# Delta-rule attention, mixture of experts and gated layer on one core: loads in another order, x ahead of the experts

**Profiler page.** The page is one execution under the profiler, slowest core; times in us unless marked ns, Lnnn a source line. Parts: engine busy times, 40 slices in busy tenths (PEclk is TensorE's granted clock), DMA queues, the critical chain, the costliest instruction groups (busy, mean ns, idle before and its releaser), DMA issues. The chain is left out here.

```text
span 1769.5 us, 41899 instructions
## 1 busy us (share of the span) xinstructions
PE 1703.5 (96%) x18182; PEld 1519.3 (86%) x18182; DVE 628.1 (35%) x1169; ACT 441.6 (25%) x852; POOL 205.6 (12%) x309
## 2 busy tenths in 40 slices
PE   5999999999997799999999999999989999999999
PEld 4788888888887689999999999999978888888887
DVE  3765566566553223222222222222244222222222
ACT  2333333333331121221112111111133222222222
POOL 2532223122121030030002100000000000000000
PEclk9999999899889899999999999999999999999999
DMA  8044333333323634112122112112012000000000
GB/s 153 4 90 109 77 89 91 78 90 97 72 57 99 242 124 166 48 36 71 36 107 71 36 36 98 36 36 71 0 62 73 19 0 19 18 0 18 0 19 18
DMA packets 171757, 113.68 MB, mean 64 GB/s; under 512 B 82224, under 2 KB 151216, under 8 KB 171600
## 3 DMA queue, kind: packets, MB, share of 16 engines
q1 hardware_dynamic: 171600, 111.33, 21.6%
HBM read 92.44 MB, written 18.87 MB: 63 GB/s over the span
## 5 line engine op out<-in xcount | busy, mean ns | idle before, releaser
L1171 DVE SCALAR_TENSOR_TENSOR hl<-ebank,hh 128x512 fp32r<-128x512 f32 x168 | 116.2, 692 | 505.1 <-ACT hh L1136 505.1
L1136 ACT ACTIVATE hh<-ebank 128x512 fp32r<-128x512 f32 x168 | 100.3, 597 | 581.0 <-PE ebank L1200 581.0
L1198 PE MATMUL ebank<-w2l,hh 128*128 128x384 f32 x672 | 226.3, 337 | 2.1 <-DVE hl L1171 2.1
L1200 PE MATMUL ebank<-w2h,hh 128*128 128x384 f32 x672 | 226.2, 337 | 0.0
L1199 PE MATMUL ebank<-w2h,hl 128*128 128x384 f32 x672 | 225.5, 336 | 0.0
L1198 PE MATMUL ebank<-xl,w1h 128*128 128x512 f32 x504 | 196.9, 391 | 9.3 <-DMA xl<-x_lo 9.3
L1200 PE MATMUL ebank<-xh,w1h 128*128 128x512 f32 x504 | 199.7, 396 | 0.0
L1199 PE MATMUL ebank<-xh,w1l 128*128 128x512 f32 x504 | 199.4, 396 | 0.0
L1198 PEld LDWEIGHTS ebank<-w2l,hh 128*128 128x128 f32 x672 | 126.2, 188 | 9.9 <-DVE hl L1171 2.9
L1199 PEld LDWEIGHTS ebank<-w2h,hl 128*128 128x128 f32 x672 | 126.1, 188 | 5.8
L1200 PEld LDWEIGHTS ebank<-w2h,hh 128*128 128x128 f32 x672 | 126.0, 188 | 0.0
(11 more groups left out here) (160 smaller groups left out, 2951.9 us busy)
## 6 DMA issues: line engine op xcount, KB each, us to landing
xh<-x_hi SPq DMA_DIRECT2D x24, 768.0 KB, 4.3
xl<-x_lo SPq DMA_DIRECT2D x24, 768.0 KB, 5.8
brep<-in_beta SPq DMA_DIRECT2D x24, 256.0 KB, 5.3
k_raw<-in_k SPq DMA_DIRECT2D x12, 384.0 KB, 4.4
v_raw<-in_v SPq DMA_DIRECT2D x12, 384.0 KB, 6.2
q<-in_q SPq DMA_DIRECT2D x12, 384.0 KB, 5.7
x_hi<-yhi SPq DMA_DIRECT2D x48, 96.0 KB, 2.1
x_lo<-ylo SPq DMA_DIRECT2D x48, 96.0 KB, 2.5
```

The costliest lines, as they stand in the source:

```text
L1136: nc.scalar.activation(hs[i][0][:, :], bank[i][:, :], ACT.Relu).then_inc(hh_done, 1)
L1171: nc.vector.scalar_tensor_tensor(out=hs[i][1][:, :], in0=bank[i][:, :], scalar=0.0, in1=hs[i][0][:, :].bitcast(F32), op0=ALU.max, op1=ALU. ...
L1198: mm(dst, stat[0], mov[1], start=first, stop=False)
L1200: return mm(dst, stat[0], mov[0], start=False, stop=last)
```

**Timings so far.**

| what | value |
|---|---|
| median of 3 runs | 1774.66 us |
| lowest and highest run | 1774.54, 1788.35 us |
| the profiled execution's own time | 1771.28 us |
| its span, first to last instruction | 1769.5 us |
| TensorE busy | 1703.5 us, 96% |
| DVE, ACT, POOL busy | 628.1, 441.6, 205.6 us |
| mean granted clock of TensorE | 0.978 |

**Task.**

```
for t in range(S):
    y[:, :, t] = einsum('bhd,bhde->bhe', q[:, :, t], state)
    v_old = einsum('bhde,bhd->bhe', state, kt)
    state = state + bt * einsum('bhd,bhe->bhde', kt, vt - v_old)
x = y as (3072, 384)
out = sum over e of p[:, e] * (relu(x @ w1[e]) @ w2[e])      # w1: 4 x 384 x 1024
out = (sigmoid(out @ w_gate) * (out @ w_val)) @ w_out         # w_gate: 384 x 1536
```

**Change tried.** Four things are changed.

First, SP's order in the loop over the windows. SP waits at the start of slot w until the third doubling step (`z2`) of both halves is done (`lz_rdy` at 8w + 6). Then it issues the parts, k, v, b and q, and only then both y stores and `load_x`. In slot 0 the loads used to go out at once, and now wait for `z2` too.

Second, the end of `run`: the recurrence of window 11 comes ahead of most of the half expert's work for window 10. Between the steps of the recurrence stand `up` of f = 0 and 1 and the first part of f = 2; the rest of `up` and all of `down` follow after `y`.

Third, `x_first`, the experts' x buffer 0 (tokens 0 to 511), lies in a tensor `room` that holds `XTf`, `Rf` and `R2` during the attention. SP loads it in the attention stage, after the last `u2`, behind `load_x(NW - 1)` and ahead of the last stores of `part`. The gated layer uses the same buffer for its own x buffer 0.

Fourth, in the experts SP loads chunk 0 of the accumulator first, then x for chunk 1, then the other five chunks; DVE waits at chunk 0 for its own part alone.

```
             for w in range(NW):
                 slot(w, w % 2, lev, rec, pre, moe)
-            moe("weigh", NW - 3, 0)
-            rec("u0", NW - 1, 1, 0)
-            for f in range(KH):
-                moe("down", NW - 3, 1, f)
-            rec("u0", NW - 1, 1, 1)
-            moe("weigh", NW - 3, 1)
-            for f, (step, o) in enumerate((("au_a", 0), ("au_b", 0), ("au_a", 1), ("au_b", 1))):
-                rec(step, NW - 1, 1, o)
-                for part in range(2):
-                    moe("up", NW - 2, f, part)
-                moe("low", NW - 2, f)
-            for t, step in enumerate(("u2", "y")):
-                for o in range(2):
-                    rec(step, NW - 1, 1, o)
-                    for f in range(2):
-                        moe("down", NW - 2, t, 2 * o + f)
-                moe("weigh", NW - 2, t)
+            m = NW - 2
+            moe("weigh", m - 1, 0)
+            for o in range(2):
+                rec("u0", NW - 1, 1, o)
+                for f in range(2 * o, 2 * o + 2):
+                    moe("down", m - 1, 1, f)
+            moe("weigh", m - 1, 1)
+            for o in range(2):
+                rec("au_a", NW - 1, 1, o)
+                moe("up", m, o, 0)
+                rec("au_b", NW - 1, 1, o)
+                moe("up", m, o, 1)
+                moe("low", m, o)
+            rec("u2", NW - 1, 1, 0)
+            moe("up", m, 2, 0)
+            rec("u2", NW - 1, 1, 1)
+            for o in range(2):
+                rec("y", NW - 1, 1, o)
+            moe("up", m, 2, 1)
+            moe("low", m, 2)
+            for part in range(2):
+                moe("up", m, 3, part)
+            moe("low", m, 3)
+            for t in range(2):
+                for f in range(KH):
+                    moe("down", m, t, f)
+                moe("weigh", m, t)
...
                 for w in range(NW):
-                    if w:
-                        store_y(w - 1, 0)
+                    sp.wait_ge(lz_rdy, 8 * w + 6)
                     if 3 <= w:
                         store_part(w - 3, 0)
                         store_part(w - 3, 1)
...
                     if w + 2 < NW:
                         sp.wait_ge(kb_done, 2 * (w + 1))
                         load_b(w + 2)
+                        sp.wait_ge(tq_rdy, 2 * (w + 1))
+                        load_q(w + 2)
                     if w:
+                        store_y(w - 1, 0)
                         store_y(w - 1, 1)
                         load_x(w - 1)
-                    if w + 2 < NW:
-                        sp.wait_ge(tq_rdy, 2 * (w + 1))
-                        load_q(w + 2)
...
                 load_x(NW - 1)
+                sp.wait_ge(u2_rdy, 2 * NW)
+                for dst, src in zip(x_first, (x_hi, x_lo)):
+                    sp.dma_start(dst.bitcast(F32), src.rearrange("(t p) n -> p t n", p=P)[:, :, 0:T])\
+                        .then_inc(x_first_in, 16)
...
-                load_x(0, 0)
-                load_x(1, 1)
                 for c in range(NCK):
                     sp.dma_start(acc[:, TT * c:TT * (c + 1), :], early.part[T * c:T * (c + 1), :]
-                                 .rearrange("(t p) d -> p t d", p=P)).then_inc(acc_in, 16)
+                                 .rearrange("(t p) d -> p t d", p=P)).then_inc(acc_in[c > 0], 16)
+                    if c == 0:
+                        load_x(1, 1)
...
-                        dve.wait_ge(acc_in, 16 * NCK)
+                        dve.wait_ge(acc_in[0], 16)
+                    elif e == 0:
+                        dve.wait_ge(acc_in[1], 16 * (NCK - 1))
...
+        room = ctx.enter_context(nc.sbuf_tensor("room", [P, 2 * H * P + 4 * H * D], F32R))
+        x_first = [room[:, H * D // P * T * i:H * D // P * T * (i + 1)].rearrange("p (t n) -> p t n", n=T)
+                   for i in range(2)]
```

More of the change, by code:

```diff
@@ L65, in past, with delta_rule_attention @@
         eng.wait_ge(semaphore, count)
-def delta_rule_attention(nc, q, k, v, beta, consts, places, x_hi, x_lo, ident, id_in, early):
+def delta_rule_attention(nc, q, k, v, beta, consts, places, x_hi, x_lo, ident, id_in, early, room, x_first, x_first_in):
     B, H, SEQ, D = q.shape
@@ L115, in delta_rule_attention @@
         Y64 = sb("Y64", [P, WH, DP], F16)
-        XTf = sb("XTf", [P, WH, P], F32R)
+        XTf = room[:, 0:WH * P].rearrange("p (h c) -> p h c", c=P)
         S = [sb(f"S{i}", [P, NP, 2, DP]) for i in range(2)]
         R = [[sb(f"R{i}{o}", [P, HH, D]) for o in range(2)] for i in range(2)]
-        Rf = [sb(f"Rf{i}", [P, HH, D], F32R) for i in range(2)]
+        Rf, R2 = ([room[:, WH * P + HH * D * (2 * n + i):WH * P + HH * D * (2 * n + i + 1)]
+                   .rearrange("p (h d) -> p h d", d=D) for i in range(2)] for n in range(2))
         U0 = [sb(f"U0_{i}", [P, HH, D]) for i in range(2)]
-        R2 = [sb(f"R2_{i}", [P, HH, D], F32R) for i in range(2)]
         Uu = [sb(f"Uu{i}", [P, HH, DP]) for i in range(2)]
@@ L1013, in normalize, with experts @@
         dve.wait_ge(p_steps, 4)
-def experts(nc, x_hi, x_lo, w1, w2, early, acc, w1raw, w2raw, w1_in, ahead):
+def experts(nc, x_hi, x_lo, w1, w2, early, acc, w1raw, w2raw, w1_in, x_first, x_first_in, ahead):
     E, D, F = w1.shape
@@ L1034, in experts @@
         w2s = [[sb(f"w2{part}{i}", [P, KF, D], F32R) for part in "hl"] for i in range(2)]
-        xs = [[sb(f"x{part}{i}", [P, KD, T], F32R) for part in "hl"] for i in range(2)]
+        xs = [x_first, [sb(f"x{part}1", [P, KD, T], F32R) for part in "hl"]]
         NHB = 4
@@ L1044, in todo @@
             return KH if e == 0 else KF
-        acc_in = sem("acc_in")
-        x_in = [sem(f"x_in{i}") for i in range(2)]
+        acc_in = [sem(f"acc_in{i}") for i in range(2)]
+        x_in = [x_first_in, sem("x_in1")]
         w2_in = sem("w2_in")
@@ L1244, in _, with gated @@
                             chunk(2 * c2 + (NCK * e + cp), e, cp, c2)
-def gated(nc, acc, ident, w_gate, w_val, w_out, out, raws, load_group, raw_in, id_in):
+def gated(nc, acc, ident, w_gate, w_val, w_out, out, raws, load_group, raw_in, id_in, x_first):
     D, F = w_gate.shape
@@ L1267, in gated @@
         stage = sb("stage", [P, TT, D])
-        xs = [[sb(f"gx{part}{i}", [P, KD, T], F32R) for part in "hl"] for i in range(2)]
+        xs = [x_first, [sb(f"gx{part}1", [P, KD, T], F32R) for part in "hl"]]
         gate = sb("gate", [P, T])
@@ L1499, in build @@
         raw_in = ctx.enter_context(nc.semaphore("raw_in"))
+        room = ctx.enter_context(nc.sbuf_tensor("room", [P, 2 * H * P + 4 * H * D], F32R))
+        x_first = [room[:, H * D // P * T * i:H * D // P * T * (i + 1)].rearrange("p (t n) -> p t n", n=T)
+                   for i in range(2)]
+        x_first_in = ctx.enter_context(nc.semaphore("x_first_in"))
         ident = ctx.enter_context(nc.sbuf_tensor("ident", [P, P], F32))
@@ L1504, in build @@
         delta_rule_attention(nc, ins["q"], ins["k"], ins["v"], ins["beta"], tables, places, x_hi, x_lo,
-                             ident, id_in, early)
+                             ident, id_in, early, room, x_first, x_first_in)
         acc = ctx.enter_context(nc.sbuf_tensor("acc", [P, B * SEQ // P, H * D], F32))
@@ L1518, in build @@
         with nc.sbuf_tensor("w2raw", [P, KF, KD * P], F32) as w2raw:
-            experts(nc, x_hi, x_lo, w1, w2, early, acc, w1raw, w2raw, w1_in,
+            experts(nc, x_hi, x_lo, w1, w2, early, acc, w1raw, w2raw, w1_in, x_first, x_first_in,
                     lambda sp: load_group(sp, 0))
-        gated(nc, acc, ident, w_gate, w_val, w_out, out, raws, load_group, raw_in, id_in)
+        gated(nc, acc, ident, w_gate, w_val, w_out, out, raws, load_group, raw_in, id_in, x_first)
 _INS = ["q", "k", "v", "beta", "moe_domain_probs", "moe_w1", "moe_w2", "moe2_w_gate", "moe2_w_val", "moe2_w_out"]
```

**Effect.** Run time went down by 2.6%.

The changed kernel takes 1732.57 us (median of 4 runs, 1731.70 to 1735.02) against 1776.93 us before (median of 4 runs, one more than in the table of before; 1774.54 to 1788.35): ratio 0.974, 95% interval 0.9695 to 0.9785. It is faster by 44 us between medians, and by 39.4 us between the profiled executions (1771.28 and 1731.90 us). The forecast was 1750 us, with 1743 to 1757 as its own range and 1738 to 1768 as the wide one.

What follows compares the result with a forecast made beforehand. TensorE, busy 96% of the span, was taken as the bound, losing time to waits and its lower clock. Terms -8.7 - 7 + 4 - 3 - 4.6 - 5 = -24.3 us gave 1747.0, forecast 1750 us, range 1743 to 1757 (80%: 1738 to 1768).

Steps and rivals of the forecast that it cites:

- Waits for x: Half expert's first `up` in the attention windows: x lands earlier and all its waits over eight windows go, -8.7 us.
- The clock: Windows 3 to 10: of 14.0 us lost at 1.2 GHz, 11.4 can be won; -7 taken, bounds -11.4 and 0.
- The 2.6 us beside `load_second`: Excess of the window with the stop at 151.50, 2.6 us of lower clock, expected to stay.
- The new place: Bulk loads beside the doubling steps delay instruction packets: 0.4 us a window over ten windows, +4 us, bounds 0 and 44.
- the margin: How late an instruction packet may be in a dense stretch before TensorE stops: 1.3 us at most, 0.8 taken.
- Window 0: First window: the 4.36 us stop goes, the new place costs up to 1.2 us; -3 us, bounds -5.5 and 0.
- End of the attention: Idle TensorE before the last `up` shrinks from 9.41 to about 4.8 us: -4.6 us, bounds -7 and -2.
- Hand-over: Attention to experts: with x in place the first matmul goes at 589.8, not 594.85; -5 us, bounds -7 and -3.
- The sum: All terms together: -24.3 us against the profiled 1771.28 us, so 1747.0; with 3.4 added, 1750 us.
- The 3.4 us added for the median: The median before lay 3.4 us above its profiled execution; the same was added to 1747.0, giving 1750.4.
- Everything works and the new place is free: Rival: all gains come, bulk loads beside the doubling steps cost nothing; -35 us, 1739 us, chance 0.15.

Runs made afterwards that it cites:

- c_wait2: The changed kernel, with x loaded only after the second half of the next window's first block step: 1818.37 us.
- a_order: The kernel before with SP's new order in the window loop alone: 1742.93 us against 1783.45 us, ratio 0.983.
- b_first: The changed kernel with the bulk loads at the first doubling step instead of the third: 1780.22 us.
- e_second: The changed kernel with the bulk loads at the second doubling step instead of the third: 1757.45 us.
- b_early0: The changed kernel, but in window 0 SP issues k, v, beta and q at once, as before: 1736.20 us.

**Why the prediction was wrong.**

- **Waits for x, -8.7 us.** Right: 8.2 us in windows 3 to 10 and 0.6 in window 2 are gone, and SP's block took 7.1 us as worked out.
- **The clock, "of the 11.4 us I take -7".** This is the step that failed most. The mechanism was right and the term mis-sized: it measured 16.3 us, 9.3 more. The clean window was taken as 42.00 us, but that one had a wait of 0.28 us, and clean windows last 41.68 in the changed kernel, so the eight windows held some 2.4 us more of the lower clock than the 14.0 worked out. The 2.6 us beside `load_second` were held to stay; that spell did not come back, though a stop of 0.58 us stood in the place of 0.67. And of the 11.4 us left, 4.4 were given up for spells behind new stops, which did not come. `c_wait2` shows that waits bring the spells, and `a_order` that all four go when the waits go.
- **The new place, +4 us.** This step failed too: it measured about 0, with no stop in windows 1 to 10 but the one at `load_second`. Stops of this kind exist (`b_first`, `e_second`: 48 and 25 us more by the medians), so the term was a real one with a wrong size. What failed is the margin, 1.3 us at most and 0.8 taken, an estimate from two stops: a packet late by 90 records (355 against 265), about 1.4 us, passed. What sets the margin stays open. The traffic was also put too low: k, v, q (384 KB each) and beta (two of 256 KB) make 1.7 MB a window, and not 1.4.
- **Window 0, -3 us.** -3.9 measured, and `b_early0` shows that the early loads bring the stop. Stops of 0.83 and 0.39 us stayed, about the 1.2 us allowed for. The four loads go out from 39.55 to 45.36 us and not at 48.
- **End of the attention, -4.6 us.** The gap fell from 9.41 to 4.06, 5.4 us; no step of the chain shows a wait, and the 0.93 us before `down` fell into the gap, as written. The row of the table has 6.0 us.
- **Hand-over, -5 us.** 9.29 to 4.32, 5.0 us.
- **The sum.** Against 1771.28 us the forecast for the profiled execution was 1747.0, measured 1731.9. Of the 15 us between them the clock is 9.3, the stops 4, and window 0 (0.9), the end (1.4) and small terms that nearly cancel the rest. The 3.4 us added for the median were a mistake too. Executions of the kernel before are longer where the granted clock is lower (1759.29 us at 0.983, 1807.03 at 0.956), so its median carried spells; without them in the windows the median lies 0.7 us above the profiled execution.
- **The rivals.** "Everything works and the new place is free" was what happened, at 1739 for a chance of 0.15; even its sum stopped 6 us short, mainly because it counted 11.4 us of clock. The bounds of the clock term, -11.4 and 0, did not hold what was measured.

**What to carry to other kernels.**

A short wait of a busy TensorE can be worth more than its length: in the windows of this kernel waits of 1.7 us and more cost 1.4 to 15 us on top, waits up to 1.5 us did so once in 21, and waits of 2.1 to 2.4 us in the experts' stage never. Price each wait with the spell behind it, from the same stretch of the same trace, and take the clean stretch from one that has neither. When a bulk load is moved, look at how dense the instructions are at the new place, and expect that the time given back at one gap may turn up at the next wait for a transfer with a fixed start.

**What was not expected of the hardware.**

- The same 1.7 MB of loads a window cost nothing that windows 4 to 10 show at the third doubling step, 25 us in all at the second and 48 us at the first (21 and 38 by the profiled executions).
- Spells at 1.2 GHz also occur without any wait: in window 11 from 491.6 to 498.4 us in the changed kernel and from 520.6 to 530.8 before, where the matmuls of the next window are missing, and in `c_wait2` from 462.1 to 468.9. Their cause stays open; no experiment touched it.
- A DVE operation on 24 elements a partition took 3.32 us beside a POOL operation of 3.44 us, and 0.18 us away from it.
- A DMA of 96 KB stood 3.96 us in SP's issuing right behind the block of k, v, beta and q, where it takes 0.33 us at 338.76. In windows 4 to 9 this was 2.5 to 4.6 us, and 0.32 us in window 10, which loads no k, beta and q. By what means the block holds it up was not tested.
